# Routed top-32 attention with experts: keys and values loaded four rows per partition, k turned first, first three score tiles in halves

### Which function is being tuned?

```python
def _attn_ref(q, k, v):                      # each (2, 8, 576, 64), float32
    scores = q @ k.transpose(0, 1, 3, 2) / 8.0
    kth = np.partition(scores, -32, axis=-1)[..., -32:-31]
    scores = np.where(scores >= kth, scores, -1e9)
    attn = np.exp(scores - np.max(scores, axis=-1, keepdims=True))
    attn = attn / (np.sum(attn, axis=-1, keepdims=True) + 1e-09)
    return attn @ v

x = attn_out.transpose(0, 2, 1, 3).reshape(1152, 512)
# then a layer of 8 experts (512 -> 1024 -> 512): each token goes to its best
# expert if that has room (capacity 288), and the output is scaled by the gate
```

### What does the change do?

The whole tiles of k and v of every pair are loaded with four successive rows of a head in one partition (`(p t)`) instead of rows 128 apart (`(t p)`); q keeps its order. The last 64 rows of both heads come in one transfer instead of two, so that a pair's q, k or v takes three transfers instead of four. In the opening k is turned before q, with 38 instead of 44 warming matmuls ahead; kT is copied in two halves with a signal each; q's first chunk is turned into a PSUM bank of its own and copied by itself, and the copies to qT move behind the second and third tile. The scores of tiles 0 to 2 are copied in two halves of 288 keys, and VectorE searches three segments after each.

```diff
@@ -36,7 +36,8 @@
     LEAD = 22
     HELD = 30
     NEXT = 6
-    WAKE = 44
+    WAKE = 38
+    HALVED = 3
     CHOSEN = 18
     PAIRWISE = PAIRS - 2
     CHECKS = PAIRWISE + 3 * (PAIRS - PAIRWISE)
@@ -222,6 +223,10 @@
         k_first_in_psum = sem("k_first_in_psum")
         lone_clean = sem("lone_clean")
         lone_ready = sem("lone_ready")
+        kT_ready = sem("kT_ready")
+        q_lead_in_psum = sem("q_lead_in_psum")
+        half_in_psum = sem("half_in_psum")
+        half_ready = sem("half_ready")
         qk_loaded = sem("qk_loaded")
         v_loaded = [sem("v_loaded0"), sem("v_loaded1")]
         qkT_in_psum = sem("qkT_in_psum")
@@ -331,25 +336,41 @@
             first = PITCH + (VOTED - PAIRS_PER_B + i) * 2 * D
             return x[:, :, first:first + 2 * D]
 
+        q_chunks = [q_nat[:, t].rearrange("p h d -> p (h d)") for t in range(TT)]
+        k_chunks = [k_nat[:, t].rearrange("p h d -> p (h d)") for t in range(TT)]
+
         def alone(eng):
 
 
             eng.nop(nofuse=True)
 
-        LOADS = 4 * 16 * 2
-        VLOADS = 4 * 16
+        LOADS = 6 * 16
+        VLOADS = 3 * 16
 
         block = ctx.enter_context(nc.Block())
 
 
         @block.sync
         def _(sp):
-            def load_heads(g, src, dst, signal):
+            def load_tails(g, src, dst, signal):
+                sp.dma_start(dst, src[2 * g:2 * g + 2, FULL * P:S, :].rearrange("h s d -> s h d")).then_inc(signal, 16)
+
+            def load_q_heads(g, signal):
                 for h in range(2):
-                    head = src[bass.ds(2 * g + h, 1), :, :].rearrange("o s d -> (o s) d")
+                    sp.dma_start(q_nat[:, 0:FULL, h, :],
+                                 q_h[2 * g + h][0:FULL * P, :].rearrange("(t p) d -> p t d", p=P)).then_inc(signal, 16)
+
+            def load_keys(g):
+                for h in range(2):
+                    sp.dma_start(k_nat[:, 0:FULL, h, :],
+                                 k_h[2 * g + h][0:FULL * P, :].rearrange("(p t) d -> p t d", p=P)).then_inc(qk_loaded, 16)
+                load_tails(g, k_h, k_nat[0:TAIL, FULL], qk_loaded)
+
+            def load_values(g, dst, signal):
+                for h in range(2):
                     sp.dma_start(dst[:, 0:FULL, h, 0:D],
-                                 head[0:FULL * P, :].rearrange("(t p) d -> p t d", p=P)).then_inc(signal, 16)
-                    sp.dma_start(dst[0:TAIL, FULL, h, 0:D], head[FULL * P:S, :]).then_inc(signal, 16)
+                                 v_h[2 * g + h][0:FULL * P, :].rearrange("(p t) d -> p t d", p=P)).then_inc(signal, 16)
+                load_tails(g, v_h, dst[0:TAIL, FULL, :, 0:D], signal)
 
             def load_qk(g):
                 if g > 1:
@@ -357,20 +378,22 @@
                 else:
                     sp.wait_ge(q_first_in_psum, 1)
                     sp.wait_ge(k_first_in_psum, 1)
-                load_heads(g, q_h, q_nat, qk_loaded)
-                load_heads(g, k_h, k_nat, qk_loaded)
+                load_q_heads(g, qk_loaded)
+                load_tails(g, q_h, q_nat[0:TAIL, FULL], qk_loaded)
+                load_keys(g)
 
             def load_v(g):
                 if g >= 2:
                     sp.wait_ge(pv_done, TILES * (g - 1))
-                load_heads(g, v_h, v_aug[:, g % 2], v_loaded[g % 2])
+                load_values(g, v_aug[:, g % 2], v_loaded[g % 2])
 
             def gather_bad(g):
 
                 sp.wait_ge(bad_found, g + 1)
                 sp.dma_start(bad_row[0:1, :], bad[:, :]).then_inc(bad_gathered, 16)
 
-            load_heads(0, q_h, q_nat, q_first_loaded)
+            load_q_heads(0, q_first_loaded)
+            load_tails(0, q_h, q_nat[0:TAIL, FULL], q_first_loaded)
             sp.wait_ge(consts_ready, 6)
             load_v(0)
             load_v(1)
@@ -382,7 +405,7 @@
                 sp.dma_start(wg_heads[h * D:(h + 1) * D, :, h, :],
                              w_gate.rearrange("(c h d) e -> h d c e", h=2, d=D)[h][:, CH - 2:CH]).then_inc(wg_heads_loaded, 16)
             for i in range(2):
-                load_heads(VOTED + i, v_h, values_of(i).rearrange("p t (h d) -> p t h d", h=2), v_nat_loaded[i])
+                load_values(VOTED + i, values_of(i).rearrange("p t (h d) -> p t h d", h=2), v_nat_loaded[i])
 
             def fill(first, last):
                 for n in range(first, last):
@@ -614,11 +637,10 @@
 
         @block.tensor
         def _(pe):
-            def transpose_nat(nat, turned, done):
+            def transpose_nat(chunks, turned, done):
 
                 for t in range(TT):
-                    last = nc.tensor.transpose(turned[:, t * P:(t + 1) * P], nat[:, t, :, :].rearrange("p h d -> p (h d)"),
-                                               ident[:, :])
+                    last = nc.tensor.transpose(turned[:, t * P:(t + 1) * P], chunks[t], ident[:, :])
                 last.then_inc(done, 1)
 
             def wake(n):
@@ -632,10 +654,13 @@
                 pe.wait_ge(consts_ready, 4)
                 pe.wait_ge(psum_clean, 1)
                 pe.wait_ge(pads_zero, 2)
-                pe.wait_ge(q_first_loaded, LOADS // 2)
-                transpose_nat(q_nat, ps_t, q_first_in_psum)
-                pe.wait_ge(k_first_loaded, LOADS // 2)
-                transpose_nat(k_nat, XR, k_first_in_psum)
+                pe.wait_ge(k_first_loaded, 3 * 16)
+                transpose_nat(k_chunks, XR, k_first_in_psum)
+                pe.wait_ge(q_first_loaded, 3 * 16)
+                nc.tensor.transpose(ps_t[:, 512:512 + P], q_chunks[0], ident[:, :]).then_inc(q_lead_in_psum, 1)
+                for t in range(1, TT):
+                    last = nc.tensor.transpose(ps_t[:, (t - 1) * P:t * P], q_chunks[t], ident[:, :])
+                last.then_inc(q_first_in_psum, 1)
 
             def load_and_transpose(g, transposed):
                 if g == 3:
@@ -645,9 +670,9 @@
                 if transposed > 0:
                     pe.wait_ge(pT_copied, transposed)
                 pe.wait_ge(nat_copied, 2 * g)
-                transpose_nat(q_nat, ps_t, qkT_in_psum)
+                transpose_nat(q_chunks, ps_t, qkT_in_psum)
                 pe.wait_ge(nat_copied, 2 * g + 1)
-                transpose_nat(k_nat, ps_t, qkT_in_psum)
+                transpose_nat(k_chunks, ps_t, qkT_in_psum)
 
             def qk_first(t):
 
@@ -655,6 +680,8 @@
                     pe.wait_ge(s_ready, t - 1)
                 for half in range(2):
                     keys = slice(half * HALF, (half + 1) * HALF)
+                    if t == 0:
+                        pe.wait_ge(kT_ready, half + 1)
                     for h in heads_of(t):
                         r = FULL if t == FULL else t - h * (FULL + 1)
                         dst = ps_s[h * TAIL:(h + 1) * TAIL, t % 2, half, 0:HALF] if t == FULL else ps_s[:, t % 2, half, 0:HALF]
@@ -663,6 +690,8 @@
                             continue
                         last = nc.tensor.matmul(dst, qT[h * D:(h + 1) * D, 0, r * P:min(S, (r + 1) * P)],
                                                 kT[h * D:(h + 1) * D, 0, keys], start=True, stop=True)
+                    if t < HALVED and half == 0:
+                        last.then_inc(half_in_psum, 1)
                 last.then_inc(s_in_psum, 1)
 
             def qk_heads(g, r):
@@ -813,7 +842,8 @@
                     if s < TILES:
                         if s == 0:
                             pe.wait_ge(lone_clean, 1)
-                            pe.wait_ge(lone_ready, 2)
+                        if s < 2:
+                            pe.wait_ge(lone_ready, s + 1)
                         if s == FULL:
                             pe.wait_ge(nat_copied, 2)
                         qk_first(s)
@@ -1033,6 +1063,13 @@
                 nc.scalar.activation(score_tile(n).rearrange("p (h s) -> p h s", h=2),
                                      ps_s[:, slot, :, 0:HALF], ACT.Copy, scale=SCALE).then_inc(s_ready, 1)
 
+            def copy_halves(t):
+
+                for half in range(2):
+                    act.wait_ge(half_in_psum if half == 0 else s_in_psum, t + 1)
+                    nc.scalar.activation(score_tile(t)[:, half * HALF:(half + 1) * HALF], ps_s[:, t % 2, half, 0:HALF],
+                                         ACT.Copy, scale=SCALE).then_inc(half_ready if half == 0 else s_ready, 1)
+
             def copy_nat(n, dst):
                 act.wait_ge(qkT_in_psum, n)
                 nc.scalar.activation(dst, ps_t[:, 0:S], ACT.Copy).then_inc(nat_copied, 1)
@@ -1112,13 +1149,13 @@
                 nc.scalar.activation(r_exp[:, :, :], r_dif[:, :, :], ACT.Exp).then_inc(rexp_ready, 1)
 
             for h in range(2):
-                head = k_h[h]
-                act.dma_start(k_nat[:, 0:FULL, h, 0:D],
-                              head[0:FULL * P, :].rearrange("(t p) d -> p t d", p=P)).then_inc(k_first_loaded, 16)
-                act.dma_start(k_nat[0:TAIL, FULL, h, 0:D], head[FULL * P:S, :]).then_inc(k_first_loaded, 16)
```

(27 more changed lines are left out.)

### What did one profiled run look like?

One profiled execution on the slowest core, in us unless ns is written; L12 is line 12 of the kernel. 1 busy time (PEld: TensorE's weight loads), 2 busy tenths in 40 slices (PEclk: granted clock), 3 DMA queues, 4 the chain that ended last, 5 costly groups with the idle time before them and its releaser, 6 DMA issues.

```text
span 439.0 us, 8795 instructions
## 1 busy us (share of the span) xinstructions
PE 390.4 (89%) x2813; PEld 338.8 (77%) x2813; DVE 288.2 (66%) x1409; ACT 238.4 (54%) x428; POOL 232.7 (53%) x225
## 2 busy tenths in 40 slices
PE   7867579789898898897989999999999999999993
PEld 6535358578687687786779889968999999999682
DVE  4999999999999999999999966502020202122110
ACT  3535477887897888888798894123212122131220
POOL 4334599789888898899899915302011101020310
PEclk9959769998999999999898999999999999999997
DMA  5330430060150230322100107969999776777400
GB/s 121 83 70 0 129 79 2 0 178 2 27 153 2 67 112 2 110 109 77 27 2 1 28 3 261 363 245 273 399 324 340 263 267 213 261 260 262 166 24 22
DMA packets 56355, 58.46 MB, mean 133 GB/s; under 512 B 37102, under 2 KB 37102, under 8 KB 56304
## 3 DMA queue, kind: packets, MB, share of 16 engines
q1 hardware_dynamic: 52912, 52.81, 38.4%
q0 software_dynamic: 2176, 4.73, 2.9%
q10 hardware_dynamic: 1216, 0.30, 0.3%
HBM read 45.99 MB, written 13.92 MB: 136 GB/s over the span
## 4 chain that ended last, share of the span: by engine, by line
PE 38%; POOL 4%; issue 3%; DVE 2%; ACT 2%; DMA 2%; SPq 0%; POOLq 0%; DVEq 0%; ACTq 0%
PE ps_s L976 14%; PE ps_s L994 11%; PE ps_o L737 4%; PE ps_t L707 2%; PE ps_o L951 2%; POOL probs L533 2%; PE ps_o L928 2%; DMA dispatched<-x,r_slot 1%; POOL rest L528 1%; PE ps_t L904 1%; ACT pT L1083 1%; PE ps_o L916 1%; DMA scores<-dispatched 1%; ACT probs L1065 1%; POOL dispatched L542 1%
## 5 line engine op out<-in xcount | busy, mean ns | idle before, releaser
L528 POOL TENSOR_TENSOR rest<-below,scores 128x576 f32<-128x576 f32 x69 | 96.1, 1409 | 39.3 <-DVE below L1279 39.3
L737 PE MATMUL ps_o<-v_aug,pT 128*128 128x128 f32 (+2 forms) x800 | 104.0, 281 | 0.0
L737 PEld LDWEIGHTS ps_o<-v_aug,pT 128*128 128x128 f32 (+1 forms) x800 | 97.2, 187 | 1.3 <-issue 1.3
L533 POOL TENSOR_TENSOR probs<-scores,probs 128x576 f32<-128x576 f32 x66 | 93.3, 1432 | 0.6 <-ACT probs L1059 0.6
L1180 ACT ACTIVATE scores<-ps_s 128x288 f32<-128x288 f32 x64 | 26.3, 410 | 100.1 <-PE ps_s L976 99.9
L1214 DVE MAX8 cand<-scores 128x8 f32<-128x96 f32 x432 | 72.1, 240 | 2.1 <-ACT scores L1033 2.1
L707 PE MATMUL ps_t<-ident,probs 128*128 128x128 f32 x360 | 55.7, 287 | 19.4 <-ACT pT L1083 12.6
L707 PEld LDWEIGHTS ps_t<-ident,probs 128*128 128x128 f32 x360 | 40.1, 145 | 34.5 <-issue 20.2
L976 PE MATMUL ps_s<-scores 128*128 128x188 f32 (+5 forms) x448 | 64.8, 302 | 0.0
L976 PEld LDWEIGHTS ps_s<-scores 128*128 128x128 f32 x448 | 62.8, 191 | 1.0 <-issue 0.7
L597 POOL DMA_INDIRECT out_dram<-yo,numbers x15 | 13.7, 917 | 92.4 <-DVE yo L1558 74.2
(11 more groups left out here) (166 smaller groups left out, 390.2 us busy)
## 6 DMA issues: line engine op xcount, KB each, us to landing
w_sb<-in_moe_w_dram SPq DMA_DIRECT2D x9, 2048.0 KB, 11.6
scores<-in_moe_w_dram SPq DMA_DIRECT2D x7, 2048.0 KB, 14.6
dispatched<-empty SPq DMA_DIRECT2D x18, 257.0 KB, 3.7
scores<-dispatched SPq DMA_DIRECT2D x21, 192.8 KB, 3.4
out_dram<-empty SPq DMA_DIRECT2D x9, 256.0 KB, 2.6
q_nat<-in_q_dram SPq DMA_DIRECT2D x16, 128.0 KB, 2.3
v_aug<-in_v_dram SPq DMA_DIRECT2D x16, 128.0 KB, 2.4
k_nat<-in_k_dram SPq DMA_DIRECT2D x14, 128.0 KB, 2.4
```

Of the source, the lines that this page charges most:

```text
L528: nc.gpsimd.tensor_tensor(rest[:, n % 3, :], below[:, n % 3, :], score_tile(n), ALU.mult).then_inc(rest_ready, 1)
L533: nc.gpsimd.tensor_tensor(probs[:, n % PROBS, 0:S], score_tile(n), probs[:, n % PROBS, 0:S], ALU.subtract).then_inc(masked_ready, 1)
L737: last = nc.tensor.matmul(dst, lhs, v_aug[:, g % 2, c, h, 0:width], start=(c == 0), stop=(c == TT - 1))
```

### How long did it take before?

| | before |
|---|---|
| time, median of 3 | 440.61 us |
| the profiled execution's own time | 440.81 us |
| its span | 439.0 us |
| busy: TensorE, VectorE, ScalarE, GpSimd | 390.4, 288.2, 238.4, 232.7 us |
| mean granted TensorE clock | 0.952 |
| first score search on VectorE | starts at 10.01 us |

### What was expected?

VectorE was taken to set the pace until about 206 us, with later engines' starts hanging on it; its searches ending 2.1 us earlier gave 440.6 - 2.1 = 438.5 us, range 436.8 to 440.6.

### Did it help?

Slower: a run takes 19.1% more time than it did.

The changed kernel took 525.97 us (median of 6 runs, 524.77 to 526.58) against 441.21 us for the kernel before on the same chip (6 runs, 440.53 to 443.17): a ratio of 1.1907, 95% interval 1.1881 to 1.1933. It is 85 us slower. The profiled execution took 524.96 us, with a span of 523.2 us and a mean granted clock of 0.883.

What follows compares the result with a forecast made beforehand.

Steps and rivals of the forecast that it cites:

- strongest way to a slower time: Rival: one row's top 32 crowd into one segment of 96, fallback search runs, about 484 us; one chance in eight.
- The size of the search: Fallback search: nine tiles of four 576-wide searches at 0.74 us and their replacements, estimated at 45 us.
- its rival: Reordered keys set off the fallback search over nine tiles, 45 us, about 484 us in all; one chance in eight.
- That it is not hidden: 100 to 206 us: VectorE sets the pace, working 104.73 of the 106 us; fallback's 45 us gives about 484 us.
- The gain of the opening: Opening: first score search starts near 7.5, 2.5 us earlier; third tile's search ends near 10.9 instead of 13.04, leaving 2.1 us.
- small waits: First searches: half a tile takes PE 0.5 to 0.6 us and VectorE as long, so small waits appear.
- the landing of k: Opening: both queues lose one of four issues of 0.5 to 0.6 us; k lands near 5.2, turned by 5.9.
- the first half of kT: Opening: half of kT is copied by 6.3 us, while q's lead chunk is turned and copied.
- the first scores: Opening: half a tile of scores ready near 6.95 us, copied by ScalarE by 7.45.
- That nothing new waits behind the opening: After the opening: tiles 3 to 5 and the next pair's loads arrive well ahead, so nothing new should wait.

### Why was the prediction wrong?

- **The outcome and its cause.** The change was forecast to gain 2.1 us (438.5 us), and it lost 85 us (525.97 against 441.21). The cause is the new order of the keys. The kernel keeps only eight scores of each segment of 96 neighbouring columns. With four successive rows of k per partition a segment holds every fourth key of a stretch of the head instead of 96 neighbours, and so two of the 9,216 score rows have 16 of their greatest 32 in one segment, the 32nd value is not found, and the fallback search goes over nine tiles for one row and three for the other, which took VectorE 66.0 and 22.4 us. With the old order put back in the changed kernel it took 440.6 us against 442.31 us before; with the new order alone put into the kernel before, 528.25 us; with the new order kept and the search never entered, 440.26 us; with the new order kept and only the segments drawn otherwise, no search ran either (449.06 us; reading every third score is slower).
- **The step that failed: the search was held for one chance in eight, not looked at.** The prediction named just this as its strongest way to a slower time, but its sum has the search at nothing, on the ground that the trace before shows none, and its range leaves it out. As a chance of an arbitrary order one in eight was somewhat low: of 200 random orders of the keys on the reference's inputs, 163 set off no search and 37 at least one, 18.5%, and of 1,600 further ones 339 did, 21%. But the order was not arbitrary and the inputs are fixed, so it could have been counted before: no row in the old order, two rows in the new. That the trace before shows no search told of the old order only.
- **The size of the search: two thirds of what it is.** The prediction priced its rival as one search of nine tiles at 45 us. One such search alone, forced in the kernel before, cost 65.0 us. In the changed kernel it took 7.3 us a tile (66.0 / 9), of which 3.04 us are the four searches (761 ns each), 2.5 us three replacements with their loads (743 and 92 ns), 0.6 us the two copies, and 1.2 us gaps between dependent instructions and at the loop's turn. The searches were sized well from a row (742 ns). What the 45 us leave for the 27 replacements is 18 us, where they took 22.5; the copies (5.5 us) and the gaps (10.5 us) were not in it. And there were two entries, so that even a right price of one would have left some 20 us out.
- **That it is not hidden: right.** The stretch before was judged bound by VectorE, and in the first search the other three engines together worked 4.1 of 66.1 us. Of the 66 us of the forced search, 65.0 came out at the end. TensorE's granted clock, 0.99 from 100 to 206 us in the kernel before, was 0.50 from 143.9 to 201.9 us in the changed one, which is its level of 1.2 GHz; TensorE had no instruction there. The Trainium skill, "TensorE: Matmul & The Clock Gate", section "What's actually happening", gives 1.2 GHz as the level of an idle array; the trace agrees. It is a sign of the stop and not its cause: VectorE's searches of 576 columns took 760 to 762 ns from first to last, before the clock fell and after. In the stretch behind (202 to 303 us) the granted clock is 0.96 again.
- **The gain of the opening: right, with two misses that partly cancel.** The first score search was to start near 7.5 and the third tile's search to end 2.1 us earlier than before. It started at 8.39, 0.9 us late, but ran through in 3.01 us, as before (3.03), where small waits had been expected to stretch it to 3.4; so the step behind it came 1.65 us earlier. That the total came near is in part luck. At the end, the change gained 1.6 us of 442.31 with the old order put back (0.9 to 2.3 by its interval) and 2.5 us with the search left out (1.7 to 3.4); both intervals hold the 2.1 us forecast.
- **The mis-sized term of the opening: the landing of k.** It was expected near 5.2, and TensorE's first transposes began at 5.74. They wait for all of k's transfers, and the last is that of the tails. It was issued at 2.16 us instead of 2.80, but the merged one of 32 KB took 3.4 us from issue to landing, where the two of 16 KB had taken 3.1, so half of the 0.64 us was lost again. The new order is not to blame: with the old order put back the merged transfer took 3.8 us, and with the new order alone in the kernel before the two single ones took 3.0. Why a merged one lands later stays open. The other 0.4 us of the late start went behind the transposes: the first half of kT was copied by 6.99 instead of 6.3, and the first scores were ready for ScalarE at 7.95 instead of 6.95.
- **That nothing new waits behind the opening: right in the main.** In the changed kernel with the search left out, VectorE worked 186.94 of the 192 us from 20 to 212, against 188.45 in the kernel before. Its waits for the small transfer that gathers the count of bad rows (`bad_row`) took 3.0 us in two instead of 1.7 in one; the gain of the opening stood at the end all the same (440.26 us against 442.31).

### What carries over to other kernels?

A kernel with a shortcut for likely data and a fallback for the rest has a time that depends on how the data lie. An edit that only reorders them, though it leaves the result as it is, draws the lot anew: count on the actual inputs how often the fallback would run, before and after, and price one run of it before weighing a gain of 2 us. Here one entry of the fallback on a whole pair cost 65 us, some 26 to 40 times the 2.5 or 1.6 us that the opening gained.

### What did the runs show of the hardware?

- VectorE's search for the eight greatest of 96 float32 values took 241 ns on neighbouring columns and 273 ns on every third (12 bytes apart), in 432 searches of each kind. The Trainium skill, "SBUF — State Buffer", section "Door 1: The DMA port swizzle (why `[64,N]` ≈ `[32,N]`)", says that at least two accesses in one 16-byte line are needed for full bandwidth and that each crossing to a new line is penalised; the trace agrees in direction, with 13% for a stride that takes one or two values of a line. The same note puts the stride that is free at 4 float32; here a stride of 3 was not free.
- Longer runs in DRAM did not shorten the small loads, and did not make the packets longer. With 1 KB instead of 256 bytes in one piece per partition and head, the median time from issue to landing of 128 KB of k and v over SyncE's queue was 2.7 us after the change against 2.4 before; with the new order alone in the kernel before it was 2.6 and 2.5, with the old order in the changed kernel 2.6 and 2.4. The tiles in SBUF hold the two heads in turn, so that each 256 bytes still land apart, and the new order alone left the count of packets as it was. The kernel before, and below it the same kernel with the new order:

```profile
DMA packets 56355, 58.46 MB, mean 133 GB/s; under 512 B 37102, under 2 KB 37102, under 8 KB 56304
DMA packets 56355, 58.46 MB, mean 111 GB/s; under 512 B 37102, under 2 KB 37102, under 8 KB 56304
```

So no run here shows what a load with longer packets would take.
- The 38 warming matmuls took 4.13 us where 44 had taken 3.92, so taking six away freed nothing in that execution (the other traces have 4.23 and 4.24 for 38, 3.90 and 4.17 for 44). It cost nothing either: the first transposes began after they had ended in both kernels, at 5.74 us against 5.33 with 38 and at 5.78 against 5.12 with 44.
